# Attention values with V stationary and the result turned through memory, inside a one-core attention and MLP kernel

## The diff under test

For tiles 4 to 11 the value product is turned round. v's 64 columns of one head are the stationary operand and the 128 queries of the turned probabilities move, so that the product comes out with head dimensions on the partitions: the first head of a pair on PSUM partitions 0 to 63, the second on 64 to 127. VectorE turns the 128 x 512 result in 32 x 32 blocks, SyncE writes it to memory in four strips, ScalarE's queue reads it back in the order of tokens, and ScalarE scales each head by the reciprocal of its sum. Centering follows two rounds later than before. k's low half is made by GpSimd (difference in place) and ScalarE (copy to the other half of the partitions) one round earlier, and its high half a round earlier. TensorE's transpose of x stands behind half the outward product and the scores; tile 11's comes at step 50, not 49. ScalarE and VectorE do their part of it later in the round.

```diff
+            def spill_out(n):
+                sp.wait_ge(o_turned, n - CT + 1)
+                strips = o_spill[n - CT].rearrange("(i r) (a b c) -> b r a i c", r=GLOB, a=KC, c=GLOB)
+                for b in range(LANES):
+                    sp.dma_start(strips[b], x[b * GLOB:(b + 1) * GLOB, n, :].rearrange("p (a i c) -> p a i c", a=KC, c=GLOB)
+                                 ).then_inc(o_spilled, 16)
...
+            def k_diff(n, units_done):            # GpSimd
+                pool.wait_ge(k_hi_stacked, n - T + 1)
+                for a in range(2):
+                    rows = slice(a * D, (a + 1) * D)
+                    if a:
+                        pool.wait_ge(split, units_done)
+                    c = nc.gpsimd.tensor_tensor(k_blk[rows], k_blk[rows], k_half[a][rows, n % 2, :, P:W].bitcast(F32),
+                                                ALU.subtract)
+                c.then_inc(k_diffed, 1)
...
                 m = 1 if i == 0 else 2
+                if n >= CT:                        # TensorE, values(g)
+                    for j in range(2 - m, 2):
+                        tile = n - 1 + j
+                        for a in range(2):
+                            h = 2 * pair + a
+                            mm = pe.matmul(ps[a * D:(a + 1) * D, O_BANK, pair * P:(pair + 1) * P],
+                                           vt[:, tile % 3, h * D:(h + 1) * D], probsT[:, g % 2, 2 * a + j, :],
+                                           start=j == 2 - m, stop=j == 1)
+                    mm.then_inc(pv_done, 1)
+                    return
...
+                outward1(r - 1, range(CT // 2))
+                if g + 1 < STEPS:
+                    scores(g + 1)
                 if extra_of(g)[0] and g < STEPS + PAIRS:
                     if last_extra > 0:
                         wait_extra(last_extra)
                     extra(g)
                     last_extra = g
-                outward1(r - 1, range(CT // 2))
-                if g + 1 < STEPS:
-                    scores(g + 1)
                 outward1(r - 1, range(CT // 2, CT))
...
+            def k_lo(n):                           # ScalarE; the VectorE function of this name is gone
+                act.wait_ge(k_diffed, n - T + 1)
+                for a in range(2):
+                    here, there = slice(a * D, (a + 1) * D), slice((1 - a) * D, (2 - a) * D)
+                    c = nc.scalar.copy(k_half[a][there, n % 2, :, P:W], k_blk[here])
+                c.then_inc(k_stacked, 1)
+            def place_out(n):
+                act.wait_ge(o_spilled, 16 * LANES * (n - CT + 1))
+                act.dma_start(x[:, n, :], o_spill[n - CT]).then_inc(o_placed, 16)
+            def scale_out(n):
+                act.wait_ge(o_placed, 16 * (n - CT + 1))
+                act.wait_ge(recip_ready, n + 1)
+                for h in range(H):
+                    head = x[:, n, h * D:(h + 1) * D]
+                    c = nc.scalar.activation(head, head, ACT.Copy, scale=recip[:, n % 2, h:h + 1])
+                c.then_inc(x_ready, 1)
...
-                if r:                              # ScalarE, round r
-                    extra(g)
+                if g % PAIRS == 1 and CT <= g // PAIRS - 1 < TT:
+                    place_out(g // PAIRS - 1)
+                if g % PAIRS == 0 and T <= g // PAIRS + 1 < TT:
+                    k_hi(g // PAIRS + 1)
                 if g % PAIRS == 1 and T <= g // PAIRS + 1 < TT:
                     q_hi(g // PAIRS + 1)
-                    k_hi(g // PAIRS + 1)
+                    k_lo(g // PAIRS + 1)
                 if g % PAIRS == 0 and g < STEPS:
                     patch_v(g // PAIRS - 1)
                 for _ in range(splits_in(r)):
                     split_hi(next(units))
+                if r:
+                    extra(g)
                 if 0 < r < STEPS - ALONE - 1:
                     exponents(g + 1)
+                if g % PAIRS == 1 and CT <= g // PAIRS - 1 < TT:
+                    scale_out(g // PAIRS - 1)
...
+                if n >= CT:                        # VectorE, finish_tile(n)
+                    V.transpose(x[:, n, :], ps[:, O_BANK, :]).then_inc(o_turned, 1)
+                    return
...
-                    if g % PAIRS == 2 and T <= g // PAIRS + 1 < TT:
-                        k_lo(g // PAIRS + 1)
                     if g % PAIRS == 0 and g <= STEPS:
                         finish_tile(g // PAIRS - 1)
-                    extra(g)
+                    if g % PAIRS == 2 and CT <= g // PAIRS - 1 < TT:
+                        center_tile(g // PAIRS - 1)
                     if g + 1 < STEPS:
                         add_bias(g + 1)
-                    if g % PAIRS == 0 and g <= STEPS:
-                        center_tile(g // PAIRS - 1)
+                    extra(g)
```

More of the change, by code:

```diff
@@ L112, in build @@
         x_spill = nc.dram_tensor("x_spill", (CT, P // GLOB, GLOB, P // GLOB, P), F32, kind="Internal").ap()
+        o_spill = nc.dram_tensor("o_spill", (TT - CT, P, C), F32, kind="Internal").ap()
         dense_x = nc.dram_tensor("dense_x", (B, H, T, P, D), F32, kind="Internal").ap()
@@ L194, in extra_of @@
             if g >= ALONE:
-                kind, n = ("x", n - 1) if j == (2 if g < STEPS else 1) else ("", 0)
+                kind, n = ("x", n - 1) if j == 2 else ("", 0)
             elif 1 <= g < PAIRS:
@@ L242, in build @@
         k_hi_stacked = sem("k_hi_stacked")
+        k_diffed = sem("k_diffed")
+        k_stacked = sem("k_stacked")
         q_lo_ready = sem("q_lo_ready")
@@ L260, in build @@
         recip_ready = sem("recip_ready")
+        o_turned = sem("o_turned")
+        o_spilled = sem("o_spilled")
+        o_placed = sem("o_placed")
         x_ready = sem("x_ready")
@@ L411, in columns_of, with k_done @@
             return slice(pairs.start * P, pairs.stop * P)
+        def k_done(n):
+            return (kT_ready, n + 1) if n < T else (k_stacked, n - T + 1)
         def outside_window(eng):
@@ L473, in load_k_blocks @@
                 else:
-                    sp.wait_ge(kT_ready, n)
+                    sp.wait_ge(*k_done(n - 1))
                 lanes = k_laid[n - T].rearrange("g r (e a) i c -> a (g r) e (i c)", a=2)
@@ L551, in unit_at @@
                 return min((g + 1) // 2, AHEAD) if g < ALONE else min(AHEAD + 2 * (g - ALONE), UNITS1)
+            def spill_out(n):
[4 more added lines that the diff above has]
+                                 ).then_inc(o_spilled, 16)
             for u in range(len(units)):
+                for n in range(CT, TT):
+                    if u == unit_at(PAIRS * (n + 1) + 1) + 1:
+                        spill_out(n)
                 for n in range(1, TT):
@@ L676, in window @@
                 i = n % T
-                pool.wait_ge(kT_ready, n)
+                pool.wait_ge(*k_done(n - 1))
                 if n >= 2:
@@ L698, in q_lo @@
                                         ALU.subtract).then_inc(q_lo_ready, 1)
+            def k_diff(n, units_done):
[7 more added lines that the diff above has]
+                c.then_inc(k_diffed, 1)
+                pool.wait_ge(k_diffed, n - T + 1)
             def patch_v(n):
@@ L729, in _ @@
                     penalties(pen, dist_of_window, halves[1])
-                if g % PAIRS == 0 and PAIRS <= g <= STEPS:
+                if g % PAIRS == 0 and PAIRS <= g <= PAIRS * CT or g % PAIRS == 2 and PAIRS * (CT + 1) < g <= STEPS + 2:
                     replace_tile(g // PAIRS - 1)
@@ L741, in _ @@
                         q_lo(g // PAIRS + 1)
+                    if g % PAIRS == 0 and T <= g // PAIRS + 1 < TT:
+                        k_diff(g // PAIRS + 1, AHEAD + 2 * (g - ALONE + 1))
             for u in units:
@@ L799, in scores @@
                         pe.wait_ge(q_lo_ready, n - T + 1)
-                    pe.wait_ge(kT_ready, n + 1)
+                    pe.wait_ge(*k_done(n))
                     if n:
@@ L839, in values @@
                     last = n - 2 if n < CT else n - 1
-                    if last >= 0:
+                    if n > CT:
+                        pe.wait_ge(o_turned, n - CT)
+                    elif last >= 0:
                         pe.wait_ge(x_ready, last + 1)
@@ L1103, in split_hi @@
                 elif u >= WIDE:
-                    act.wait_ge(x_ready, TT)
+                    act.wait_ge(o_turned, TT - CT)
                 nc.scalar.copy(w_hi(u), stage[:, u % 3, :]).then_inc(hi_split, 1)
@@ L1258, in _ @@
                     exponents(g + 1)
-                if r:
-                    extra(g)
+                if g % PAIRS == 1 and CT <= g // PAIRS - 1 < TT:
+                    place_out(g // PAIRS - 1)
+                if g % PAIRS == 0 and T <= g // PAIRS + 1 < TT:
+                    k_hi(g // PAIRS + 1)
                 if g % PAIRS == 1 and T <= g // PAIRS + 1 < TT:
                     q_hi(g // PAIRS + 1)
-                    k_hi(g // PAIRS + 1)
+                    k_lo(g // PAIRS + 1)
```

## The program it belongs to

```python
# q, k, v: (2, 8, 768, 64); n_global = 8, n_local = 96
scores = q @ k.T / sqrt(64) - slope[h] * dist      # masked outside the window and the global keys
a = exp(scores - max); a = a / (sum(a) + 1e-9)
x = (a @ v)  -> (2, 768, 512)
xn = (x - mean) / sqrt(var + 1e-6) * g_ln
x = x + relu(xn @ w_ch1) @ w_ch2                   # w_ch1: 512 x 2048
u = x + (relu(x.T @ w_tok1) @ w_tok2).T            # over the 768 tokens
out = u + relu(u @ w_ch1') @ w_ch2'                # w_ch1': 512 x 1536
```

## Baseline

| | |
|---|---|
| Median of 3 runs (range) | 600.49 us (598.6 to 601.51) |
| Profiled execution, its time and span | 601.83 us, 600.0 us |
| TensorE matmul busy | 588.9 us, 98% of the span |
| TensorE weight load busy | 498.5 us, 83% |
| VectorE / ScalarE / GpSimd busy | 304.3 / 244.7 / 250.4 us |
| Granted TensorE clock, mean | 1.0 |
| Share of TensorE in the chain that ended last | 91% |
| of that, value products (L851) | 5% |

### One profiled run, no edit

The page is one execution under the profiler, slowest core; times in us unless marked ns, Lnnn a source line. Parts: engine busy times, 40 slices in busy tenths (PEclk is TensorE's granted clock), DMA queues, the critical chain, the costliest instruction groups (busy, mean ns, idle before and its releaser), DMA issues.

```text
span 600.0 us, 8515 instructions
## 1 busy us (share of the span) xinstructions
PE 588.9 (98%) x2950; PEld 498.5 (83%) x2950; DVE 304.3 (51%) x716; ACT 244.7 (41%) x540; POOL 250.4 (42%) x246
## 2 busy tenths in 40 slices
PE   8899999999999999989999999999999999999997
PEld 7888888888888888878888887888888888888886
DVE  6689699577878997543220116862221323231012
ACT  4677575665657564424544445221111111111100
POOL 5853576868586776547667766200000000000000
PEclk9999999999999999999999999999999999999999
DMA  8751656466454623223554544210210112010001
GB/s 179 171 119 43 180 136 155 110 142 152 113 142 105 159 72 93 84 70 115 149 152 138 145 144 122 85 57 1 83 59 0 70 48 83 9 71 0 1 0 71
DMA packets 107836, 57.42 MB, mean 96 GB/s; under 512 B 54676, under 2 KB 96148, under 8 KB 107796
## 3 DMA queue, kind: packets, MB, share of 16 engines
q1 hardware_dynamic: 103280, 55.07, 34.5%
q10 hardware_dynamic: 4516, 1.84, 1.1%
HBM read 50.59 MB, written 9.44 MB: 100 GB/s over the span
## 4 chain that ended last, share of the span: by engine, by line
PE 91%; DVE 4%; ACT 2%; DMA 1%; issue 1%; POOL 1%; ACTq 0%; DVEq 0%
PE ps L749 27%; PE ps L750 27%; PE ps L751 27%; PE ps L851 5%; PE ps L816 2%; PE ps L829 1%; PE ps L771 1%; ACT probs L1155 1%; DMA k_raw<-in_k 1%; DVE probs L1428 1%; POOL w_lo_a L665 1%; DVE recip L1494 1%; DMA stage<-in_moe_w_ch 1%; DVE x L1701 0%; DVE qT_lo L1454 0%
## 5 line engine op out<-in xcount | busy, mean ns | idle before, releaser
L665 POOL TENSOR_TENSOR w_lo_a<-stage,w_hi_a 128x512 fp32r<-128x512 f32 x94 | 124.5, 1345 | 32.9 <-ACT w_hi_a L1106 32.2
L749 PE MATMUL ps<-xT_hi,w_hi_a 128*128 128x512 f32 (+1 forms) x240 | 93.7, 390 | 1.9 <-DVE hT_lo L1542 1.7
L1684 DVE SCALAR_TENSOR_TENSOR hT_lo<-ps,hT_hi 128x512 fp32r<-128x512 f32 x36 | 24.9, 692 | 137.3 <-ACT hT_hi L1292 137.3
L751 PE MATMUL ps<-xT_hi,w_lo_a 128*128 128x512 f32 (+1 forms) x240 | 93.4, 389 | 0.0
L750 PE MATMUL ps<-xT_lo,w_hi_a 128*128 128x512 f32 (+1 forms) x240 | 93.4, 389 | 0.0
L749 PE MATMUL ps<-w_hi_a,hT_hi 128*128 128x512 f32 x232 | 92.4, 398 | 0.0
L751 PE MATMUL ps<-w_hi_a,hT_lo 128*128 128x512 f32 x232 | 90.5, 390 | 0.0
L750 PE MATMUL ps<-w_lo_a,hT_hi 128*128 128x512 f32 x232 | 90.5, 390 | 0.0
L1292 ACT ACTIVATE hT_hi<-ps 128x512 fp32r<-128x512 f32 x36 | 21.5, 598 | 168.1 <-PE ps L751 168.1
L1446 DVE STREAM_TRANSPOSE probsT<-probs 32x256 f32<-32x256 f32 (+1 forms) x212 | 70.5, 333 | 8.4 <-ACT probs L1155 5.6
L1155 ACT ACTIVATE probs<-probs,neg_max 128x256 f32<-128x256 f32 (+1 forms) x96 | 46.4, 485 | 32.9 <-DVE neg_max L1428 32.8
(11 more groups left out here) (144 smaller groups left out, 1028.7 us busy)
## 6 DMA issues: line engine op xcount, KB each, us to landing
stage<-in_moe_w_ch SPq DMA_DIRECT2D x120, 256.0 KB, 2.9
vt<-in_v SPq DMA_DIRECT2D x12, 256.0 KB, 3.3
q_blk<-q_laid SPq DMA_DIRECT2D x12, 256.0 KB, 4.0
x_spill<-xc SPq DMA_DIRECT2D x12, 256.0 KB, 2.1
out<-x SPq DMA_DIRECT2D x12, 256.0 KB, 2.1
q_laid<-in_q SPq DMA_DIRECT2D x48, 32.0 KB, 2.7
k_laid<-in_k SPq DMA_DIRECT2D x48, 32.0 KB, 2.8
xc<-k_laid SPq DMA_DIRECT2D x12, 128.0 KB, 3.1
```

The lines of the kernel that those rows point to most:

```text
L665: nc.gpsimd.tensor_tensor(w_lo(u), stage[:, u % 3, :], w_hi(u).bitcast(F32), ALU.subtract).then_inc(split, 1)
L749: pe.matmul(dst, a_hi, b_hi, start=first, stop=False)
L751: return pe.matmul(dst, a_lo, b_hi, start=False, stop=last)
L1684: V.scalar_tensor_tensor(hT_lo[:, f % 2, :], ps[:, H2_BANK + f % 2, :], 0.0, hT_hi[:, f % 2, :].bitcast(F32), ALU.max, ALU.subtract).then_ ...
```

## A guess before measuring

TensorE was taken to bound the kernel where the change acts. Products -8 us, waits for x +5 and chunk-closing tiles +2 summed to about -1 to -3 us: 598.0 us predicted, range 590 to 608.

## On the chip

New time over old: 1.020, so slower.

The kernel with the change takes 612.85 us (median of 5 runs, 611.49 to 613.74) against 600.57 us for the kernel before on the same chip: a ratio of 1.020, 95% interval 1.0185 to 1.0215. It is 12.3 us slower, outside the predicted range of 590 to 608 us.

What follows compares the result with a forecast made beforehand.

Steps and rivals of the forecast that it cites:

- the value products get cheaper: Value products, tiles 4 to 11: each block of 16 records saves 0.55 us; about 15 full blocks gain 8 us.
- changing the array's shape: In each value block: an estimated 0.2 us on top of about nine slots of 0.107 us, some 0.96 us.
- the two heads' streams overlap: In the value block: heads of a pair use different column halves; if streams overlap, a block is about nine slots.
- the load of 128 columns of weights: Old value products: 0.107 us a record is the price of this load, with the stream hidden behind it.
- The way to "slower": Value blocks: streams not overlapping cost 3 us more, with 7 us of waits about 609 us; slower by over 0.5%: 0.31.
- The wait for x: TensorE's turn of x: centering ends near 221.1, TensorE arrives near 220.3; 0.8 us of waiting for six tiles, 5 us.
- The exponentials in front of the scaling: On ScalarE: they ended at 219.35 before; moving centering and k's low half makes them about a microsecond earlier.
- The eight scalings: On ScalarE, behind the exponentials: some 1.4 us before x can be centered.
- Statistics and centering: On VectorE, after the scaling: about 1.6 us, ending near 221.1.
- TensorE reach the turn: Turn of x, put behind half an outward product and the scores: TensorE gets there near 220.3.
- The later turn of the last tile: Tiles 7 and 11 close a chunk, with half an outward product left before the next hidden product: about 1 us each.

## Afterwards

### Why the prediction was wrong

The main cause is TensorE's wait for centered x. The value result of tiles 4 to 11 now goes through VectorE's block turn, memory, and eight scalings by ScalarE before VectorE can center it, and this chain ends 1.1 to 2.9 us after TensorE is ready to turn x, in all eight tiles: 14.5 us of waiting, where the kernel before had none. The failed step of the prediction is the size of that wait, put at 5 us. Letting the centering read another tile, so that it waits for nothing, brought the time from 612.85 to 600.21 us, 12.6 us, with all added copies, DMAs and scalings still in place.

**That the value products get cheaper: right, and the size too, for a wrong reason.** The prediction gave 0.55 us saved in each block of 16 records, 8 us in all. The block went from 1.72 to 1.02 us, and the hidden product before it from 2.73 to 2.81 us, so the net is 0.61 us for a full block; twelve full and two half blocks, less 0.09 us of switching for each of the fourteen, give 12 x 0.70 + 2 x 0.22 - 14 x 0.09 = 7.6 us. A whole round without a turn or a wait shrank by 0.57 us (7.76 to 7.19), which makes it nearer 7 us. The 0.2 us that the prediction estimated for changing the array's shape stand in no row of the kernel before; the 0.70 us less the 0.57 us leave 0.13 us for it. The prediction took a record's stream for as long as an fp32r matmul of 256 columns and let the two heads' streams overlap. With the order changed so that sides change only at every fourth record, the block still took 1.08 us, which makes about 0.070 us for a record without any overlap of sides, an estimate. A record moves twice the columns in 60% of the time once it loads half as many: the old 0.107 us was in the main the load of 128 columns of weights, as the prediction read it. The way to "slower" that the prediction named, streams that do not overlap, is therefore not what happened (its terms, 3 us more for the blocks and 7 us of waits on 600.5 us, also add up to 610.5 us and not to the 609 us that it gave).

The Trainium skill, page "TensorE: Matmul & The Clock Gate", section "LDWEIGHTS (loading the stationary operand)", has the load time go with the number of columns, as columns / 1.2 in ns; worked out from that, the estimates are 107 ns for 128 columns and 53 ns for 64. The 0.107 us between the starts of the old records agree, and the 0.064 us of the new ones lie a little above the second. The page "TensorEngine Tiling (Array Packing)" of the Trainium skill, section "Performance Considerations", recommends the swap of stationary and moving operand with column tiling where 64 columns move; the traces agree that the block gets shorter. Its section "Key Properties" lets different tiles load and multiply in parallel; the exchanged order, which leaves less room for that, took 1.08 us against 1.02 us, so here that explains about 0.1 of the 0.70 us, by the estimate above.

**The wait for x: the mechanism was named, and its size was the term that failed.** The prediction had 0.8 us for six tiles, 5 us. It was 1.1 to 2.9 us for all eight, 14.5 us. The round with the longest wait, that of step 42, shows the pieces. The exponentials in front of the scaling were to end about 1 us sooner than the 3.49 us after the round's start that they took before; they ended at 3.83 us, since 5.6 us of probability turns on VectorE, which had themselves waited for ScalarE, stood before the bias. The eight scalings took 2.0 us, not 1.4. Statistics and centering took 2.85 us behind them, not 1.6, because the centering pass took 1.66 us beside a GpSimd subtraction, where 0.75 us is its time alone. The three are 1.3, 0.6 and 1.25 us. Against that stands an error the other way: the prediction had TensorE reach the turn 4.4 us after the round's start, which is where the turn stood before; with half an outward product (1.48 us) and the scores (0.49 us) put in front and the block 0.55 us shorter it is 5.9 us by the prediction's own terms, and 5.96 us was measured. With that arrival its chain, at 5.2 us, would have given no wait at all. So both moments were wrong, and the predicted 0.8 us is the difference of two errors.

**Which link of the chain ends last.** It is not the same in every tile. Scaling before the exponentials instead of behind them gave 606.91 us, 5.9 us less. But for tiles 4 to 6 the waits fell by 0.1 us or less: the centering pass started sooner and took 1.84 to 1.88 us instead of 0.84 to 1.10. In the kernel with the change as it stands it ended 0.54 to 0.56 us after a GpSimd subtraction in seven of eight tiles: the low half of q for tiles 4 to 7, other low halves for 9 to 11, which had started 0.15 us before it. Tiles 9 and 10 gave most of the gain, and a stretch of low clock went with them. Scaling by VectorE in one pass gave 608.62 us, 4.2 us less; there the read from memory held VectorE up in four tiles, and in all five that TensorE waited for, the pass took 2.82 to 2.84 us and ended behind q's low half in the same way. So for tiles 4 to 6 GpSimd's subtraction ends the chain, for 8 to 10 ScalarE's scaling has the largest part, and no single link, taken away alone, gave the 12.6 us back. GpSimd's low half of q in another place, the obvious next thing to try, was not run.

**What the prediction left out.** Behind the two longest waits, 2.7 and 2.9 us, the clock fell: the round that followed shows a granted clock of 0.50, the lower level of 1.2 GHz, for 3 us, and matmuls of 0.39 us that last 0.63 us. From the rounds this cost about 3.3 us. After the waits of 1.9 us and less it stayed at full speed. The length of the wait alone does not tell, though: in the run with the exchanged order of the products the clock also fell behind a wait of 1.96 us, and with one head scaled it did not behind one of 2.29 us. Also, the scaling sits in front of the next ReLU on ScalarE. With no wait for x, and seven of eight heads left unscaled, the kernel took 597.47 us against 600.21 us: 2.7 us.

**The later turn of the last tile: named, and near in size, half of it by luck.** Prediction: about 1 us each for the two tiles that close a chunk. With the old value products in the new order the kernel took 603.29 us, 3.0 us more than before, and 2.3 us of that are in steps 48 to 51, where tile 11 is now turned a step later and, on VectorE, the ReLU's low half stands behind the low half of that tile. Of the 2.3 us about 1.5 are lost clock behind a wait of 2.57 us, which the prediction did not have; the round that turns tile 7, the other one, grew by 0.3 us. No run shows a gain from moving k's low half off VectorE; it was not tried alone.

The account, then: about -7.6 us from the products, +14.5 us of waits for x, +3.3 us of lower clock, -1.9 us at step 48, where the kernel before had a wait that is gone, +0.7 us of a new one at step 51. That is 9.0 of the 12.2 us by which the rounds of steps 19 to 51 grew. The other 3 us are spread over delays of under 0.6 us each, which I did not separate. Whether a later turn of x with the whole change kept would collect what the products save was not tried; the best that any run reached was 597.47 us, with most of the scaling left out.

### What to carry to other kernels

A shorter operation on the bounding engine is worth its saving only if nothing that the engine needs soon gets a longer way: write the new way of the result as one chain, with each queue's earlier work in it, and compare its end with the moment when the bounding engine asks for it, round by round. Here the waits for that chain, 14.5 us, were about twice what the matmuls saved. Where several links of such a chain end within a microsecond of each other, removing one alone gives back only part. And look at what runs beside the last link: the centering pass started sooner and ended no sooner, because it stood until a GpSimd subtraction was over.

### What the runs showed of the hardware

- True float32 value products with 128 stationary columns and 64 moving ones cost 0.107 us a record; with 64 stationary and 128 moving ones 0.064 us, by the distance of starts in blocks of 16. Kernel after, weight loads and matmuls by form (count, then busy us and mean ns of one):

```profile
L893 PE MATMUL ps<-probsT,vt 128*64 128x128 f32 x240 | 17.1, 280 | 0.0
L902 PE MATMUL ps<-vt,probsT 128*128 128x64 f32 x112 | 14.3, 267 | 0.0
...
L902 PEld LDWEIGHTS ps<-vt,probsT 128*128 128x128 f32 x112 | 13.8, 192 | 0.0
L893 PEld LDWEIGHTS ps<-probsT,vt 128*64 128x64 f32 x240 | 12.7, 136 | 5.8 <-issue 5.1 <-DVE probsT L1525 0.7
```

  The load's record fell from 192 to 136 ns with the columns; the matmul's own record barely moved (267 to 280 ns), though it moves twice the columns. The price is in the distance between starts, not in the duration.

- The clock behind a wait, kernel after, by stretches of the timeline (us, busy time and count of TensorE, its loads, VectorE, ScalarE, GpSimd, granted clock, DMA share, GB/s):

```profile
229.00:232.00 3.00, 0.58 (x5) 0.61 (x6) 2.89 (x7) 1.41 (x3) 2.96 (x3) 0.97 0.08 30
232.00:235.00 3.00, 3.00 (x9) 2.35 (x9) 1.89 (x5) 1.57 (x5) 1.64 (x2) 0.50 0.36 102
235.00:238.00 3.00, 3.00 (x14) 2.46 (x13) 2.88 (x10) 0.18 (x1) 0.00 (x0) 0.96 0.31 78
```

  TensorE's wait of 2.88 us, from 228.54 to 231.42, ends in the first stretch; the granted clock is halved in the next one, and nine matmuls fit where fourteen do in the third.

- VectorE's centering pass with both large inputs in SBUF takes 0.75 us alone and up to 2.84 us beside a GpSimd subtraction of 128 x 1024; where a GpSimd subtraction had started before it and still ran, the pass ended 0.53 to 0.58 us after the subtraction in every run, whether it had started 0.1 or 2 us behind it. The Trainium skill, page "SBUF — State Buffer", section "Who interferes with whom", says that a VectorE instruction with two SBUF inputs contends with a GpSimd instruction that reads SBUF, over a shared port pair that is an exclusive lock; the 2.84 us beside GpSimd's 2.36 us agrees.
